# Attention on one core: bias tiles made already while the score chain fills, scores later on four PSUM banks, inputs loaded in another order

## The edit

Tiles 12 to 35 now go two to a step into steps -3 to 8, steps -3 to -1 being those in which only scores of the first three steps are made. Tiles 13 and 15 are flushed by ScalarE. In a step ScalarE takes the exponentials before the flush. The bias sum lies in a fourth bank of the score tensor; from step 12 on, when all bias is made, each score tile has two banks with 288 columns in each. Loads of inputs 2, 3 and 4 are issued earlier in the queue: after the stores of tiles 0 and 2 (before: 6 and 8) and in step 0 (before: 2).

```diff
--- before.py
+++ after.py
@@ -132,10 +132,10 @@
 
     def acc(self, t, piece):
         assert t < self.PRE or piece == 0
-        return self.pairs[t % self.ACCS][:, piece] if t < self.PRE else self.one[:]
+        return self.pairs[t % self.ACCS][:, piece] if t < self.PRE else self.one
 
     def on_vector(self, t):
-        return t % 3 == 1 if t < self.PRE else t % 2 == 1
+        return t % 3 == 1 if t < self.PRE else t % 2 == 1 and t >= self.PRE + 4
 
     def wait_flushed(self, eng, t):
 
@@ -344,16 +344,23 @@
     xo = [place(f"at_xo{e}", [P, S], carried.XO + S * e) for e in range(XO)]
     with ExitStack() as ctx:
         ps = Space(nc, ctx, "at_").ps
-        score_all = ps("score", [P, 3 * 512])
-        made.one = ps("bias_acc", [P, 512])
+        score_all = ps("score", [P, 4 * 512])
         turn = [ps(f"turn{n}", [P, 512]) for n in ("_lower", "_upper")]
         turn_r = ps("turn_r", [P, 512])
         outp = ps("out", [P, 512])
 
+    HALF = S // 2
+    made.one = score_all[:, 3 * 512:4 * 512]
     score = [score_all[:, 0:S], score_all[:, 3 * 512 - S:3 * 512]]
-    FIRST = made.PRE + 2
-    bias_steps = range((made.TILES - FIRST) // 2)
-    assert FIRST + 2 * len(bias_steps) == made.TILES
+    halves = [score_all[:, 1024 * a:1024 * a + 1024].rearrange("p (c j) -> p c j", c=2)[:, :, 0:HALF] for a in range(2)]
+    bias_steps = range(-LEAD, (made.TILES - made.PRE) // 2 - LEAD)
+    FOUR = bias_steps.stop + LEAD
+    assert made.PRE + 2 * len(bias_steps) == made.TILES and len(bias_steps) > LEAD
+
+    def tile(s):
+
+
+        return made.PRE + 2 * (s + LEAD)
 
     padded = sem("padded")
     scored_rem = sem("scored_rem")
@@ -413,14 +420,14 @@
         given.load_ident(sp)
         given.load(sp, 0)
         given.load(sp, 1)
-        for t in range(FIRST):
+        for t in range(made.PRE):
             made.store(sp, t)
-            if t in (made.EDGE + 2, made.EDGE + 4):
-                given.load(sp, 2 + (t - made.EDGE - 2) // 2)
+            if t in (0, 2):
+                given.load(sp, 2 + t // 2)
         for s in bias_steps:
-            made.store(sp, FIRST + 2 * s)
-            made.store(sp, FIRST + 2 * s + 1)
-            if s == 2:
+            made.store(sp, tile(s))
+            made.store(sp, tile(s) + 1)
+            if s == 0:
                 given.load(sp, 4)
             for i in range(TILES):
                 if of_tile(0, i) - LEAD == s - 1:
@@ -428,7 +435,7 @@
                     given.load_bias(sp, 1, i)
         given.last_bias(sp, made.TILES)
         for i in range(TILES):
-            if of_tile(0, i) - LEAD > len(bias_steps) - 2:
+            if of_tile(0, i) - LEAD > bias_steps.stop - 2:
                 sp.wait_ge(biased, 2 * of_tile(0, i))
                 given.load_bias(sp, 1, i)
         next_bias = range(2 * B - 1, UNITS - 1, B)
@@ -484,8 +491,11 @@
                 own, n, c = slice(REM * a, REM * a + REM), 0, column(s, 0)
             else:
                 own, n, c = slice(0, P), 2 * i - 1 + a, column(s, a)
+            def view(t):
+                return t if s < FOUR else t.rearrange("p (c j) -> p c j", c=2)
+
             nc.vector.tensor_tensor_reduce(
-                out=probs(s, a)[own], in0=score[a][own], in1=bias[own, n],
+                out=view(probs(s, a)[own]), in0=(score if s < FOUR else halves)[a][own], in1=view(bias[own, n]),
                 scale=-(D ** -0.5), scalar=3.0e38, op0=ALU.add, op1=ALU.min,
                 accum_out=low[own, c:c + 1]).then_inc(biased, 1)
 
@@ -511,34 +521,28 @@
                 made.vector_constant(dve)
             if t >= made.LAG and made.on_vector(t - made.LAG):
                 made.take_vector(dve, t - made.LAG)
-        made.maxima(dve, FIRST - 2)
+        made.maxima(dve, made.PRE)
         for t in range(made.PRE - made.LAG, made.PRE):
             if made.on_vector(t):
                 made.take_vector(dve, t)
-        made.maxima(dve, FIRST - 1)
-        for s in range(LEAD):
-            for a in range(2):
-                bias_and_min(s, a)
-            if s == 1:
-                made.take_vector(dve, FIRST - 1)
-                invert(0)
-                made.maxima(dve, FIRST)
-        made.maxima(dve, FIRST + 1)
-        for s in range(NS):
-            t = FIRST + 2 * s
-            if s + 1 < NS:
+        made.maxima(dve, made.PRE + 1)
+        for s in range(-LEAD, NS):
+            t = tile(s)
+            if -1 <= s < NS - 1:
                 invert(s + 1)
             if s + LEAD < NS:
                 for a in range(2):
                     bias_and_min(s + LEAD, a)
             if t + 2 < made.TILES:
                 made.maxima(dve, t + 2)
-            take_upper(s)
-            if s in bias_steps:
+            if s >= 0:
+                take_upper(s)
+            if s in bias_steps and made.on_vector(t + 1):
                 made.take_vector(dve, t + 1)
             if t + 3 < made.TILES:
                 made.maxima(dve, t + 3)
-            ahead.vector(dve, *order[s])
+            if s >= 0:
+                ahead.vector(dve, *order[s])
 
     def scalar(act):
         def exps(s):
@@ -575,29 +579,29 @@
                 act.wait_ge(made.const_ready, 1)
             if t >= made.LAG and not made.on_vector(t - made.LAG):
                 made.take_scalar(act, t - made.LAG)
-        made.relu(act, FIRST - 2)
+        made.relu(act, made.PRE)
         for t in range(made.PRE - made.LAG, made.PRE):
             if not made.on_vector(t):
                 made.take_scalar(act, t)
-        made.relu(act, FIRST - 1)
-        exps(0)
-        made.take_scalar(act, FIRST - 2)
-        made.relu(act, FIRST)
-        exps(1)
-        made.relu(act, FIRST + 1)
-        for s in range(NS):
-            t = FIRST + 2 * s
+        made.relu(act, made.PRE + 1)
+        for s in range(-LEAD, NS):
+            t = tile(s)
             if s >= 2:
                 take_out(s - 2)
+            if 0 <= s + 2 < NS:
+                exps(s + 2)
             if s in bias_steps:
                 made.take_scalar(act, t)
-            if s + 2 < NS:
-                exps(s + 2)
             if t + 2 < made.TILES:
                 made.relu(act, t + 2)
-            take_lower(s)
+            if s in bias_steps and not made.on_vector(t + 1):
+                made.take_scalar(act, t + 1)
+            if s >= 0:
+                take_lower(s)
             if t + 3 < made.TILES:
                 made.relu(act, t + 3)
+            if s < 0:
+                continue
             ahead.scalar(act, *order[s])
             if s == NS - 2:
 
@@ -653,6 +657,16 @@
             def part(a, c0, c1):
                 return nc.tensor.matmul(score[a][:, c0:c1], queries[a], k[e][rows[a], c0:c1], start=True, stop=True)
 
+            if s >= FOUR:
+                if s == FOUR:
+                    made.wait_flushed(pe, made.TILES - 1)
+                for half in range(2):
+                    for a in range(2):
+                        last = nc.tensor.matmul(halves[a][:, half], queries[a], k[e][rows[a], HALF * half:HALF * half + HALF],
+                                                start=True, stop=True)
+                        if half:
+                            last.then_inc(scored, 1)
+                return
             part(0, FULL * P, S).then_inc(scored_rem, 1)
             part(1, REM, S)
             part(0, 0, FULL * P).then_inc(scored, 1)
@@ -682,22 +696,19 @@
         pe.wait_ge(padded, 2)
         for t in (made.PRE - 4, made.PRE - 3):
             made.wait_flushed(pe, t)
-        scores(0)
-        made.sum(pe, FIRST - 2)
-        scores(1)
-        made.sum(pe, FIRST - 1)
-        scores(2)
-        for t in (made.PRE - 2, made.PRE - 1):
-            made.wait_flushed(pe, t)
-        for s in range(NS):
+        for s in range(-LEAD, NS):
             if s + LEAD < NS:
                 scores(s + LEAD)
             if s in bias_steps:
-                made.sum(pe, FIRST + 2 * s)
-            turn_tile(s)
+                made.sum(pe, tile(s))
+            if s == 0:
+                for t in (made.PRE - 2, made.PRE - 1):
+                    made.wait_flushed(pe, t)
+            if s >= 0:
+                turn_tile(s)
             if s in bias_steps:
-                made.sum(pe, FIRST + 2 * s + 1)
-            if s:
+                made.sum(pe, tile(s) + 1)
+            if s > 0:
                 product(s - 1)
         product(NS - 1)
```

## The computation

```python
scores = scale * np.matmul(q, k.transpose(0, 1, 3, 2))          # B=4, H=8, S=576, D=64
psi_rel = np.log1p(np.abs(rel))                                  # rel = i - j
psi_i = np.log1p(np.maximum(pos[:, None].astype(np.float32), 1.0))
x = (psi_rel / psi_i)[..., None]
h = np.maximum(x @ w1 + b1, 0.0)                                 # 32 hidden units
bias = h @ w2                                                    # one value per head
scores = scores + bias.transpose(2, 0, 1)[None, :, :, :]
scores = scores - np.max(scores, axis=-1, keepdims=True)
attn = np.exp(scores)
attn = attn / (np.sum(attn, axis=-1, keepdims=True) + 1e-09)
attn_out = np.matmul(attn, v).astype(np.float32)
# x: (2304, 512)
h = np.maximum(np.maximum(x @ w1, x @ w2), x @ w3)               # d_ff 768
y = h @ w_out
out = (sigmoid(y @ w_gate) * (y @ w_val)) @ w_out2               # d_ff 1536
```

## Baseline

| what | value |
|---|---|
| time, median of 3 runs | 1034.76 us (1034.23 to 1037.44) |
| profiled execution, its own time | 1037.38 us |
| its span | 1035.6 us |
| TensorE busy | 982.5 us (95%) |
| VectorE busy | 710.5 us (69%) |
| ScalarE busy | 440.0 us (42%) |
| GpSimd busy | 225.3 us (22%) |
| score matmuls (L654), busy / mean / count | 110.7 us / 461 ns / 640 |
| chain that ended last: TensorE, VectorE, ScalarE | 85%, 8%, 2% |

### One profiled run, no edit

The page is one execution under the profiler, slowest core; times in us unless marked ns, Lnnn a source line. Parts: engine busy times, 40 slices in busy tenths (PEclk is TensorE's granted clock), DMA queues, the critical chain, the costliest instruction groups (busy, mean ns, idle before and its releaser), DMA issues.

```text
span 1035.6 us, 21850 instructions
## 1 busy us (share of the span) xinstructions
PE 982.5 (95%) x8662; PEld 887.8 (86%) x8662; DVE 710.5 (69%) x1636; ACT 440.0 (42%) x1030; POOL 225.3 (22%) x349
## 2 busy tenths in 40 slices
PE   5789999999998899999999998999999998999998
PEld 2355888888878899999999998999999998788887
DVE  7798677776767896887956757787978778421210
ACT  6488778877773211111125652314232233222210
POOL 0123566445467211201010031112111110000000
PEclk9799999999998999999999999999999999999999
DMA  6565564445031012031143211312313118524220
GB/s 190 199 201 171 145 235 134 138 141 153 25 116 58 1 67 87 22 112 63 62 154 103 70 41 63 112 70 65 111 46 110 47 47 272 185 93 153 93 101 31
DMA packets 78406, 110.95 MB, mean 107 GB/s; under 512 B 7393, under 2 KB 48993, under 8 KB 78305
## 3 DMA queue, kind: packets, MB, share of 16 engines
q1 hardware_dynamic: 78304, 109.56, 32.8%
HBM read 67.97 MB, written 41.56 MB: 106 GB/s over the span
## 4 chain that ended last, share of the span: by engine, by line
PE 85%; DVE 8%; ACT 2%; issue 2%; DMA 2%; POOL 1%; SPq 0%; DVEq 0%; POOLq 0%; ACTq 0%
PE bank L1543 44%; PE bank L1579 15%; PE at_score L654 9%; PE bank L1562 7%; PE at_out L673 5%; DVE at_prob L487 4%; PE at_bias_acc L251 2%; ACT bias_out L228 1%; PE at_turn_lower L622 1%; DMA scratch_bias<-bias_out 1%; PE pb_acc L251 1%; DVE t_lo L858 1%; PE at_turn_upper L622 1%; DVE pb_unit L210 1%; DVE u_r L1297 1%
## 5 line engine op out<-in xcount | busy, mean ns | idle before, releaser
L1543 PE MATMUL bank<-t_hi,u_hi 128*128 128x288 f32 x1176 | 349.1, 297 | 11.9 <-DVE t_lo L858 5.6
L1543 PE MATMUL bank<-t_hi,u_lo 128*128 128x288 f32 x1176 | 349.5, 297 | 0.0
L1543 PE MATMUL bank<-t_lo,u_hi 128*128 128x288 f32 x1176 | 349.1, 297 | 0.0
L1543 PEld LDWEIGHTS bank<-t_hi,u_hi 128*128 128x128 f32 x1176 | 223.4, 190 | 13.8 <-DVE t_lo L858 6.3
L1543 PEld LDWEIGHTS bank<-t_lo,u_hi 128*128 128x128 f32 x1176 | 223.5, 190 | 0.0
L1543 PEld LDWEIGHTS bank<-t_hi,u_lo 128*128 128x128 f32 x1176 | 223.5, 190 | 0.0
L1410 ACT COPY u_p<-bank 128x288 f32<-128x288 f32 x84 | 33.2, 395 | 275.4 <-PE bank L1543 275.4
L487 DVE CUSTOM_DVE_ANT_0 at_prob<-at_score,ai_bias 128x576 f32<-128x576 f32 x128 | 91.8, 755 | 45.0 <-PE at_score L654 43.1
L654 PE MATMUL at_score<-ai_qkv 64*128 64x64 f32 (+1 forms) x640 | 110.7, 461 | 10.9 <-DVE at_low L487 8.9
L460 POOL TENSOR_SCALAR at_prob<-at_prob,at_rinv 128x576 f32<-128x576 f32 x128 | 94.3, 749 | 86.6 <-DVE at_rinv L495 86.6
L654 PEld LDWEIGHTS at_score<-ai_qkv 64*128 64x128 f32 x640 | 73.4, 191 | 39.7 <-issue 18.7
(11 more groups left out here) (104 smaller groups left out, 1660.8 us busy)
## 6 DMA issues: line engine op xcount, KB each, us to landing
ai_qkv<-in_qkv SPq DMA_DIRECT2D x16, 928.0 KB, 7.2
scratch_g<-u_r SPq DMA_DIRECT2D x24, 576.0 KB, 2.9
g_raw<-scratch_g SPq DMA_DIRECT2D x9, 1536.0 KB, 7.0
scratch_bias<-bias_out SPq DMA_DIRECT2D x36, 295.5 KB, 3.3
scratch_h<-u_r SPq DMA_DIRECT2D x12, 576.0 KB, 2.9
h_raw<-scratch_h SPq DMA_DIRECT2D x8, 864.0 KB, 4.7
ai_bias<-scratch_bias SPq DMA_DIRECT2D x16, 288.0 KB, 2.9
u_raw<-in_moe_w SPq DMA_DIRECT2D x36, 128.0 KB, 3.0
```

The lines of the kernel that those rows point to most:

```text
L1543: last = nc.tensor.matmul(to, w[:, weight, kt], t[c][:, act, kt], start=(kt == 0 and s == 0), stop=(kt == 1 and s == 2))
```

## On the chip

New time over old: 0.990, so faster.

The changed kernel takes 1027.70 us (median of 6 runs, 1025.52 to 1028.50) against 1038.37 us for the kernel before (median of 6, 1034.23 to 1041.45): 10.7 us less, ratio 0.990 with a 95% interval from 0.9873 to 0.9927. The span of the profiled execution fell from 1035.6 to 1026.4 us.

What follows compares the result with a forecast made beforehand. The prediction took TensorE to bound the kernel almost throughout. It summed 2.5 (loads), 2 (clock), 2.7 (fewer steps with tiles, less tiles moved into the fill) and 4 (matmuls) to about 11 us: 1024 us, range 1013 to 1033 us.

Steps and rivals of the forecast that it cites:

- a better fill: In the fill: 2.5 us back from loads issued earlier and about 2 us from less time at the low clock.
- earlier loads: In the fill: input loads issued at tiles 0 and 2 shorten the wait for a bias store, 2 to 3 us back.
- the clock: In the fill: four more bias tiles keep TensorE busier, so less time at the low clock, about 2 us.
- the tiles moved there: In the fill: the added bias tiles take back perhaps 2 us of the 4.7 us saved in later steps.
- two steps fewer with bias tiles: In attention: steps with tiles lie 5.44 us apart, others 3.10 us; two fewer with tiles save 4.7 us.
- equal score matmuls: Scores from step 12 on, 68 steps: four equal matmuls may balance the halves and hide weight loads better, 4 us expected.
- an upper bound: Scores from step 12 on: at most 0.4 us a step, 28 us in all, of which a seventh was expected.
- the new order on ScalarE: In steps with tiles: exponentials ahead of the flush use time in which ScalarE waits; counted as nothing.
- The way to the other side: Twelve steps with tiles: exponentials delay each flush by 2 us, equal matmuls bring nothing; some 1043 us; slower by over 0.3%: 0.08.

## Looking back

### Why the prediction was right in its sum and not in its terms

The prediction was 1024 us, 11 us under the kernel before, put together from a better fill (2.5 us from earlier loads and 2 us from the clock, less 2 us for the tiles moved there), two steps fewer with bias tiles (4.7 us), and equal score matmuls (4 us). Measured were 1027.70 us against 1038.37 us, 10.7 us. The direction and the size held; the absolute time lies 3.7 us above the forecast mostly because the kernel before measured higher too (1038.37 us against the 1034.76 us that the sum started from). The terms did not all hold. That the sum came out is in part luck: in the traces the fill lost 1.8 us instead of winning 2.5, while the score matmuls won about 2 us more than forecast and a wait that was not in the sum 0.6 us.

**The main cause: equal score matmuls, worth 6 us where 4 were forecast.** Four matmuls of 288 columns instead of 64, 512, 512 and 64 save 0.10 us a step from step 12 on. By the starts of ScalarE's output copies, one to a step, the 54 steps from copy 13 to copy 67 took 166.73 us before and 161.16 us after, and over all steps with equal matmuls that is about 6 us of the 9.2 us by which the span fell; 4 us were forecast, a seventh of an upper bound. It was isolated from both sides. The changed kernel with scores in three banks took 167.36 us for these steps, and as a whole 1035.38 us against 1036.65 us for the kernel before (ratio 0.9993, 0.9976 to 1.001), so that without this part no gain can be measured. The kernel before with this part alone took 160.84 us for the steps and 1030.11 us against 1037.09 us in all (0.9924, 0.9900 to 0.9948).

**It is the widths, not the banks.** With two banks to each score tile but 64 and 512 columns in the old order and without the wait for the shared bank, the steps took 167.02 us again. The prediction's reason, that equal matmuls balance the halves of the rows and hide the weight loads, fits the traces: the eighth weight load of a step's scores starts 0.97 us after the first with unequal widths, and with equal ones all eight are over in 0.79 us; and a record of 64 and one of 512 columns take 898 ns together, two of 288 columns 856 ns. Which of these, balance, loads or shorter records, sets the 0.10 us was not taken apart, and no other split than these two was run. The Trainium skill, page "TensorEngine Tiling (Array Packing)", section "Gotcha 1: PSUM Pressure", says that different row tiles cannot access the same PSUM bank at the same time; the kernel before orders two matmuls for its shared bank, and the runs show that this order cost nothing measurable; no run lets both halves use one bank at once.

**Two steps fewer with bias tiles: right.** TensorE's steps 9 and 10, which lost their tiles, took 5.65 and 4.86 us before and 3.09 and 2.97 us after, 4.45 us less against 4.7 forecast. A further 0.6 us was not in the sum: the last block of the bias came 8.4 us after the last flush ended, through a store of 3.35 and a load of 3.65 us, and attention waited for it (3.71 us to copy 13, against 3.07 us for the steps around it). Made two steps earlier, it is no longer waited for; with the tiles moved but scores in three banks the same step took 3.07 us.

**The fill: the step that failed.** Some 2.5 us were to be won there, net, on the premise that TensorE bounds the kernel almost throughout; instead the first output started at 53.62 us against 52.46 us, and at 52.50 us in a second profile, so that it cost 0 to 1.2 us, and the seven steps after it 0.7 us more. Of its three terms one was right in direction, one did not show and one was too small:

- The clock did recover earlier: scores took 1.34 us at 35 us, where the kernel before still needed 2.47 us at 39 us. In slices of 10 us the granted clock was 0.75 and 0.57 from 30 to 50 us before, and 0.94 and 0.89 from 20 to 40 us after. That is 6.8 against 1.7 us of TensorE's work lost, some 5 us less where 2 us were forecast (an estimate from these four values, worth its full amount only if TensorE sets the pace).
- The earlier loads were to give 2 to 3 us by shortening the wait for a store. That store ended at 31.75 us with the loads early and at 31.80 us with the loads of inputs 2 and 3 back in their old places, and the sum of tile 13 behind it started at 34.50 us (33.37 us in a second profile) and at 34.54 us: 0 to 1.2 us, and not 2 to 3. With the old places the first output started at 59.33 us, but mostly by a half clock that lasted up to 51 us in that execution; the kernel took 1029.36 us, too near the changed kernel's 1027.61 to 1027.70 us to settle it.
- The four tiles moved into the fill cost more than the 2 us that were counted. All of them go through one bank, and TensorE waited 1.34 to 1.42 us for ScalarE's flush in each of the three steps; the sums of nine tiles from 34.5 to 52.1 us start 2.2 us apart on the mean. From 44 to 69 us some 90% of the chain of waits then lies on VectorE, which is busy without a break from 50 to 60 us, and not on TensorE. With the shorter half clock counted at 5 us and the loads at nothing, the first output's lag of 0 to 1.2 us leaves some 5 to 6 us for the tiles (an estimate, with the new order on ScalarE in it).

The prediction gave the new order on ScalarE nothing. With the flush ahead of the exponentials again the kernel took 1029.11 us, which is no difference that can be told, and its first output started at 55.24 us; but 0.83 us of that lag stand ahead of the first exponential, and a stretch at half clock from 53 to 57 us covers the rest. So nothing is shown against it.

**The way to the other side, in which later flushes lose 15 us**, did not come: steps with tiles took 5.55 us as against 5.44 before, and ScalarE's exponentials fit into time in which it waited for the sum (0.70 and 0.75 us of waiting at two flushes with the old order, 0.27 and 0.32 us with the new one). Its sum does not come out either: 2 us in each of twelve steps are 24 us and not 15, and 15 us lost against 5 won from 1034.76 us are 1045 us and not 1043.

**What stays open:** everything but the equal matmuls is worth 1.3 us by one comparison (scores in three banks, 1035.38 against 1036.65 us), 1.8 us by a second (two banks to a tile with 64 and 512 columns, 1034.86 against 1036.65 us) and 2.5 us by a third (the whole change against four banks alone, 1027.61 against 1030.11 us). Only the second is clear of the spread of its runs (ratio 0.9980, 0.9965 to 0.9995). Part of that spread is the granted clock, which differs from one execution to the next in the fill and behind attention. The flushes of tiles 13 and 15 on ScalarE and the earlier load of input 4 were not run alone.

### What to carry to other kernels

Here a saving of 0.10 us in a step that is repeated 68 times was worth more than all that was done to a fill held by several engines: look for such a step first, and measure it over many steps, where it stands clear of the spread between runs. When two halves of TensorE's rows work side by side and PSUM has room, try equal pieces instead of a cut at the bank border. Before counting idle time of one engine in a fill as room for more work, count what the other engines and the queue must do for that work. And before a later output is put down to an edit, look in the trace whether the lag is already there ahead of the edited place, and whether the clock was the same.

### What the runs showed of the hardware

- The same score columns on the same rows cost a step 3.07 us as 64, 512, 512, 64 and 2.97 us as four times 288, with records of 428 ns for 288 columns, 629 ns for 512 and 269 ns for 64: two of 288 take 42 ns less than one of 64 and one of 512.
- A bank shared by both halves of the rows, with a wait between the two matmuls that use it, cost nothing that shows: 167.36 us for 54 steps with it, 167.02 us without.
- The granted clock is part of the spread between executions. TensorE idled 1.4 to 2.4 us at a time from 29 to 34 us in the kernel before, and its scores then ran at 1.2 GHz (2.47 us instead of 1.35 us, granted clock 0.57 from 40 to 50 us); with one idle piece of 4.65 us, in the kernel with loads in the old places, they did so up to 51 us. Runs of one kernel go with it: the kernel before took 1033.99 us at a mean granted clock of 0.992 and 1040.61 us at 0.980.
- The fill is not all of it. From the last output copy to the end, where all these kernels run the same layers, eight profiles took 721.0 to 725.8 us. The changed kernel's two took 723.15 and 720.98 us, with a granted clock of 0.90 and 0.97 from 300 to 350 us; these 2.2 us are more than half of the 4.1 us between their spans.
